# One product and one scan for both kinds of list members in a routing search

**Profile.** How to read it: one execution, slowest core, us unless ns; L and a number is a source line. 1 busy time by engine, 2 the same in 40 slices (tenths; PEclk the granted TensorE clock), 3 DMA queues, 4 the chain that set the end, 5 groups by cost and what they waited for, 6 DMA issues and landing times.

```text
span 811.2 us, 17725 instructions
## 1 busy us (share of the span) xinstructions
PE 778.0 (96%) x5989; PEld 741.8 (91%) x5989; DVE 458.0 (56%) x1136; ACT 465.5 (57%) x980; POOL 530.7 (65%) x500
## 2 busy tenths in 40 slices
PE   7999996399999999999999999999999999999997
PEld 6888885289999999999999999999999999999997
DVE  6999998785674576358535863585356523330001
ACT  5777775152774287428733873377337735863654
POOL 8888882577775278528852885288528863964563
PEclk9999998599999999999999999999999999999999
DMA  6776693230140041004000400040004004100000
GB/s 194 218 218 206 200 329 118 78 118 2 58 129 1 30 156 31 11 21 162 25 17 14 166 20 22 9 168 20 30 1 167 20 30 156 30 1 30 1 1 30
DMA packets 33739, 65.68 MB, mean 81 GB/s; under 512 B 4560, under 2 KB 20944, under 8 KB 33280
## 3 DMA queue, kind: packets, MB, share of 16 engines
q1 hardware_dynamic: 27072, 50.36, 18.9%
q0 software_dynamic: 3136, 9.64, 3.7%
q10 hardware_dynamic: 3456, 4.72, 1.6%
HBM read 55.26 MB, written 9.44 MB: 80 GB/s over the span
## 4 chain that ended last, share of the span: by engine, by line
PE 92%; DVE 3%; issue 2%; DMA 1%; POOL 1%; ACT 1%; SPq 0%; DVEq 0%; POOLq 0%; ACTq 0%
PE o_ps L1478 8%; PE o_ps L1480 8%; PE o_ps L1479 8%; PE m_ps L1458 6%; PE m_ps L1462 6%; PE m_ps L1466 6%; PE o_ps L1418 4%; PE m_ps L1400 3%; PE a_ps L640 3%; PE m_ps L1398 3%; PE o_ps L1420 3%; PE o_ps L1419 3%; PE m_ps L1401 3%; PE y_ps L607 3%; PE xr_ps L583 2%; PE y_ps L597 2%
## 5 line engine op out<-in xcount | busy, mean ns | idle before, releaser
L1094 POOL TENSOR_TENSOR t_lo<-whole,t_hi 128x384 fp32r<-128x384 f32 x190 | 212.8, 1122 | 85.8 <-ACT t_hi L1184 84.0
L1126 POOL TENSOR_TENSOR whole<-whole,below 128x384 f32<-128x384 f32 x126 | 137.1, 1088 | 129.8 <-ACT below L1203 129.3
L1478 PE MATMUL o_ps<-w_out_hi,t_hi 128*128 128x384 f32 x378 | 127.7, 338 | 0.3 <-POOL t_lo L1094 0.2
L1480 PE MATMUL o_ps<-w_out_hi,t_lo 128*128 128x384 f32 x378 | 126.5, 335 | 0.0
L1479 PE MATMUL o_ps<-w_out_low,t_hi 128*128 128x384 f32 x378 | 126.4, 334 | 0.0
L1458 PE MATMUL m_ps<-y_hi,w_in_hi 128*128 128x384 f32 x288 | 99.7, 346 | 0.0
L1462 PE MATMUL m_ps<-y_hi,w_in_low 128*128 128x384 f32 x288 | 96.6, 335 | 0.0
L1199 ACT ACTIVATE whole<-m_ps 128x384 f32<-128x384 f32 x96 | 47.1, 490 | 65.3 <-PE m_ps L1466 63.1
L1183 ACT ACTIVATE whole<-m_ps 128x384 f32<-128x384 f32 x48 | 23.6, 492 | 93.0 <-PE m_ps L1398 85.1
L1203 ACT ACTIVATE below<-below 128x384 f32<-128x384 f32 x128 | 67.3, 526 | 16.8 <-ACT below L1200 0.8
L1478 PEld LDWEIGHTS o_ps<-w_out_hi,t_hi 128*128 128x128 f32 x378 | 71.0, 188 | 1.4 <-issue 0.9
(11 more groups left out here) (278 smaller groups left out, 1880.6 us busy)
## 6 DMA issues: line engine op xcount, KB each, us to landing
w_raw<-w SPq DMA_DIRECT2D x16, 1536.0 KB, 6.8
f_in<-f_t SPq DMA_DIRECT2D x48, 96.0 KB, 2.4
k_in<-k_t SPq DMA_DIRECT2D x48, 96.0 KB, 2.6
q_in<-q_t SPq DMA_DIRECT2D x48, 96.0 KB, 2.4
v_in<-v_rows SPq DMA_DIRECT2D x24, 192.0 KB, 2.8
x_scratch<-x_row ACTq DMA_DIRECT2D x24, 192.0 KB, 2.6
w_in_raw<-w_in SPq DMA_DIRECT2D x1, 3072.0 KB, 11.1
w_out_raw<-w_out SPq DMA_DIRECT2D x1, 3072.0 KB, 21.3
```

Source lines behind the costliest of these rows:

```text
L1094: nc.gpsimd.tensor_tensor(t_lo[n % RING][:], whole[n % 3][:], t_hi[n % RING][:], ALU.subtract).then_inc(lo_made, 1)
L1126: nc.gpsimd.tensor_tensor(tile[:], tile[:], below[m % 2][:], ALU.subtract).then_inc(g_made, 1)
L1478: nc.tensor.matmul(o_ps[t][:], hi[:, rows], w_out_hi[:, m, :], start=(m == 0), stop=False)
L1480: ins = nc.tensor.matmul(o_ps[t][:], lo[:, rows], w_out_hi[:, m, :], start=False, stop=(m == MI - 1))
```

**Old kernel.**

| what | value |
|---|---|
| median of 3 runs | 812.57 us (812.31 to 813.05) |
| the profiled execution's own time | 813.0 us |
| its span | 811.2 us |
| PE busy | 778.0 us, 96% |
| PEld busy | 741.8 us, 91% |
| DVE busy | 458.0 us, 56% |
| ACT busy | 465.5 us, 57% |
| POOL busy | 530.7 us, 65% |
| PE in the chain that ended last | 92% |
| 172.9 to 757.0 us: PE busy | 584.0 of 584.1 us |
| 150.9 to 162.3 us: PE busy, its clock | 2.81 us, 0.50 of full speed |

**Task.**

```python
logits = x @ w_gate
order = np.argsort(-logits.flatten())
for idx in order:
    tok, e = (int(idx) // E, int(idx) % E)
    if assigned[tok] >= 0 or counts[e] >= cap:
        continue
    assigned[tok] = e
    counts[e] += 1
...
h = np.maximum(x[mask] @ w1[e], 0.0)
out[mask] = h @ w2[e]
...
h = x @ w_in
g = np.where(h > 0.0, h, alpha * (np.exp(np.minimum(h, 0.0)) - 1.0))
return (g @ w_out)
```

**Patch.** Sure members and ties are marked side by side in one tile, `picked`. One pair of products counts both (48 columns instead of 24), one scan over both carries the counts from tile to tile, so that the sure ones get the first places of the list and the ties the next. The product `offset_ps` and the scan `listed` are gone, and a place at or beyond `cap` falls out of the list. A search has one visit and one mark less, and the visit of the list's product stands at another place in PE's queue. In the first search the comparison with the line does not multiply by `open_tok`. The step that writes `own` comes after the list's marks in every search and has one operation more.

```diff
-    VISITS, MARKS = 2 * ROUNDS + 4, 3 * ROUNDS + 4
+    VISITS, MARKS = 2 * ROUNDS + 3, 3 * ROUNDS + 3
...
-                visits = {("h", 5): 0, ("h", 6): 1, ("y", 4): 2, ("g01", 0): 3}
+                visits = {("h", 5): 0, ("h", 6): 1, ("g01", 0): 2}
             elif start:
...
-                          ("g01", 0): 8, ("g", 2): 9, ("g", 4): 10, ("o", 0): 11, ("g", 6): 12, ("g", 7): 13, ("g", 8): 14, ("g", 9): 15}
+                          ("g01", 0): 8, ("g", 2): 9, ("g", 4): 10, ("o", 0): 11, ("g", 6): 12, ("g", 7): 13, ("o", 4): 14}
             else:
...
-                          ("h", 7): 8, ("y", 4): 9, ("y_end", 0): 10, ("y_end", 2): 11, ("g01", 0): 12, ("g", 3): 13, ("o", 0): 14, ("o", 2): 15}
+                          ("h", 7): 8, ("y", 4): 9, ("y_end", 0): 10, ("y_end", 2): 11, ("g01", 0): 12, ("g", 3): 13, ("g", 5): 14}
...
-                        nc.tensor.matmul(tie_ps[:, 0:tiles], not_before[:], tie_here[:], start=True, stop=True)
-                        ins = nc.tensor.matmul(tie_ps[:, tiles:2 * tiles], ones[:], tie_here[:], start=True, stop=True)
-                    elif at == 2:
-                        ins = nc.tensor.matmul(offset_ps, before[:], listed[:, tiles - 1:tiles], start=True, stop=True)
+                        hits = picked[:].rearrange("p a t -> p (a t)")
+                        nc.tensor.matmul(rank_ps[:, 0:2 * tiles], not_before[:], hits, start=True, stop=True)
+                        ins = nc.tensor.matmul(rank_ps[:, 2 * tiles:4 * tiles], ones[:], hits, start=True, stop=True)
...
+                if fresh:
+                    v.tensor_scalar(over_line[:, 0], best_here, t, None, ALU.is_ge)
+                    then(v.tensor_scalar(over_line[:, 1], best_here, t, None, ALU.is_gt))
...
+                def mark_picked():
+                    at_turn(picked[:, 1], first[:], ALU.is_equal, tie_at)
+                    if fresh:
+                        at_turn(picked[:, 0], first[:], ALU.is_equal, over_line[:, 1]).then_inc(hit_ready, 1)
+                        return
+                    then(at_turn(sure[:], first[:], ALU.is_equal, over_line[:, 1]))
+                    v.scalar_tensor_tensor(out=picked[:, 0], in0=own[:], scalar=turn_max[:, 0:1], in1=sure[:],
+                                           op0=ALU.is_equal, op1=ALU.add).then_inc(hit_ready, 1)
...
                 def take():
...
+                    then(v.tensor_scalar(sure[:], place_by[:, 1], float(cap), None, ALU.is_lt))
+                    then(v.tensor_tensor(sure[:], tie_earlier[:], sure[:], ALU.add))
+                    then(v.tensor_tensor(sure[:], sure[:], first[:], ALU.mult))
+                    then(v.tensor_tensor(own[:], own[:], sure[:], ALU.add))
...
                 if fresh:
-                    mark_ties()
...
+                    mark_picked()
+                    count_hits()
+                else:
+                    count_hits()
+                    mark_picked()
+                then(v.tensor_tensor(tie_earlier[:], tie_earlier[:], over_line[:, 1], ALU.add))
...
+                then(v.tensor_scalar(unpicked[:], picked[:], -4095.0, 4095.0, ALU.mult, ALU.add))
 
                 seen()
-                then(v.tensor_tensor_scan(carry[:], tie_ps[:, tiles:2 * tiles], consts["zero_t"][:], 0.0, ALU.add, ALU.add))
-                then(v.tensor_tensor(rank_at, carry[:], tie_ps[:, 0:tiles], ALU.add))
-                then(v.scalar_tensor_tensor(out=accept_at, in0=rank_at, scalar=need[:, 0:1], in1=tie_here[:], op0=ALU.is_lt, op1=ALU.mult))
-                then(v.tensor_tensor(member_at, accept_at, sure[:], ALU.add))
...
-                seen()
-                then(v.tensor_tensor(place[:], absent[:], offset_ps.to_broadcast([P, tiles]), ALU.add))
+                v.tensor_tensor(place_by[:].rearrange("p a t -> p (a t)"), rank_ps[:, 0:2 * tiles], unpicked[:].rearrange("p a t -> p (a t)"), ALU.add)
+                then(v.tensor_tensor_scan(carry[:].rearrange("p a t -> p (a t)"), rank_ps[:, 2 * tiles:4 * tiles], zero_pair[:], 0.0, ALU.add, ALU.add))
+                then(v.tensor_tensor(place_by[:], place_by[:], carry[:], ALU.add))
+                then(v.tensor_tensor(place[:], place_by[:, 0], place_by[:, 1], ALU.min))
                 bits = 6
...
-                if fresh:
-                    take()
+                take()
```

More of the change, by code:

```diff
@@ L848, in route_and_feed @@
     LIST_PARTS = 4
-    VISITS, MARKS = 2 * ROUNDS + 4, 3 * ROUNDS + 4
-    VISITS_FIRST, MARKS_FIRST = 2 * ROUNDS + 4, 3 * ROUNDS + 3 + LIST_PARTS
+    VISITS, MARKS = 2 * ROUNDS + 3, 3 * ROUNDS + 3
+    VISITS_FIRST, MARKS_FIRST = 2 * ROUNDS + 3, 3 * ROUNDS + 2 + LIST_PARTS
     def visits_till(r, n):
@@ L884, in route_and_feed @@
         sure = sb("sure", [P, tiles])
+        picked = sb("picked", [P, 2, tiles], BF16)
+        unpicked = sb("unpicked", [P, 2, tiles])
+        place_by = sb("place_by", [P, 2, tiles])
         first_rhs = sb("first_rhs", [P, tiles, 2 * TT, 2], BF16)
@@ L887, in route_and_feed @@
         turn_max = sb("turn_max", [P, 1])
-        tie_here = sb("tie_here", [P, tiles], BF16)
         tie_earlier = sb("tie_earlier", [P, tiles])
@@ L891, in route_and_feed @@
         tmp8 = sb("tmp8", [P, experts])
[L892 to L895, removed]
+        carry = sb("carry", [P, 2, tiles])
+        zero_pair = sb("zero_pair", [P, 2 * tiles])
         slot_hi = sb("slot_hi", [P, tiles], I32)
@@ L929, in route_and_feed @@
         sums_ps = r_ps[:, 128:128 + 2 * tiles * experts]
-        tie_ps = r_ps[:, 32:32 + 2 * tiles]
-        offset_ps = r_ps[:, 80:81]
+        rank_ps = r_ps[:, 256:256 + 4 * tiles]
         ids_ps = r_ps[:, 96:96 + 2 * TT]
@@ L942, in route_and_feed @@
         full = r_ps[:, 128:128 + experts]
-        rank, accept, taken, member, slot_lo = [r_ps[:, 136 + i * tiles:136 + (i + 1) * tiles] for i in range(5)]
+        slot_lo = r_ps[:, 136:136 + tiles]
         at_sixth = r_ps[:, 360:360 + tiles * 2 * TT].rearrange("p (t a) -> p t a", a=2 * TT)
@@ L952, in route_and_feed @@
         first_sums = m_ps[0][:, P + 8:P + 8 + 2 * experts]
-        first_tie, first_rank, first_accept, first_taken, first_member, first_slot_lo = [
-            m_ps[0][:, 160 + i * tiles:160 + (i + 1) * tiles] for i in range(6)]
+        first_tie, first_slot_lo = [m_ps[0][:, 160 + i * tiles:160 + (i + 1) * tiles] for i in range(2)]
         first_parts = m_ps[1][:, 0:2 * tiles * TT].rearrange("p (t a) -> p t a", a=2 * TT)
@@ L1330, in visit @@
                             if t and t % (tiles // LIST_PARTS) == 0:
-                                pe.wait_ge(hit_ready, marks_till(r, 3 * rounds + 4 + t // (tiles // LIST_PARTS)))
+                                pe.wait_ge(hit_ready, marks_till(r, 3 * rounds + 3 + t // (tiles // LIST_PARTS)))
                                 pe.sem_inc(pe_turn, 1)
@@ L1602, in search @@
                 lim = first_limit if fresh else limit
-                sums_at, tie_at, rank_at, accept_at, taken_at, member_at, slot_at = (
-                    (first_sums, first_tie, first_rank, first_accept, first_taken, first_member, first_slot_lo) if fresh else
-                    (sums, tie, rank, accept, taken, member, slot_lo))
+                sums_at, tie_at, slot_at = (first_sums, first_tie, first_slot_lo) if fresh else (sums, tie, slot_lo)
                 ways = consts["ways"]
@@ L1656, in search @@
                 best_here = best[:] if fresh else best_ps
-                v.scalar_tensor_tensor(out=over_line[:, 0], in0=best_here, scalar=t, in1=open_tok[:], op0=ALU.is_ge, op1=ALU.mult)
-                then(v.scalar_tensor_tensor(out=over_line[:, 1], in0=best_here, scalar=t, in1=open_tok[:], op0=ALU.is_gt, op1=ALU.mult))
+                if fresh:
+                    v.tensor_scalar(over_line[:, 0], best_here, t, None, ALU.is_ge)
+                    then(v.tensor_scalar(over_line[:, 1], best_here, t, None, ALU.is_gt))
+                else:
+                    v.scalar_tensor_tensor(out=over_line[:, 0], in0=best_here, scalar=t, in1=open_tok[:], op0=ALU.is_ge, op1=ALU.mult)
+                    then(v.scalar_tensor_tensor(out=over_line[:, 1], in0=best_here, scalar=t, in1=open_tok[:], op0=ALU.is_gt, op1=ALU.mult))
                 both = [P, 2, tiles, experts]
@@ L1661, in search @@
                 v.tensor_tensor(held_over[:], held[:].unsqueeze(1).to_broadcast(both), over_line[:].unsqueeze(3).to_broadcast(both), ALU.mult).then_inc(hit_ready, 1)
-                def mark_ties():
-                    v.scalar_tensor_tensor(out=tie_here[:], in0=first[:], scalar=turn_max[:, 0:1], in1=tie_at, op0=ALU.is_equal, op1=ALU.mult).then_inc(hit_ready, 1)
-                def take():
-                    then(v.tensor_tensor(taken_at, tie_earlier[:], accept_at, ALU.add))
-                    then(v.tensor_tensor(taken_at, taken_at, first[:], ALU.mult))
-                    then(v.tensor_tensor(own[:], own[:], taken_at, ALU.add))
@@ L1672, in keep_out, with at_turn @@
[L1672 to L1676, removed]
```

(33 more changed lines are left out.)

**Estimate beforehand.** The prediction took PE to bound the kernel from the first expert on; 812.6 - 0.5 (first search) - 0.7 (removed products) + 10.5 (waits) = 821.9 us, lowered to 821.0 us, range 810.6 to 826.0.

**Outcome.** Change in run time: +1.6%.

The changed kernel took 825.9 us (median of 4 runs, 824.1 to 826.2), the kernel before 812.6 us on the same chip. The ratio is 1.0158, 95% interval 1.0146 to 1.0169, so it is 13.3 us slower. The range of 810.6 to 826.0 us holds the time near its upper end. The profiled execution of the first session took 824.1 us.

The account below looks back on a forecast made before the run.

Parts of the forecast that it names:

- Why the chain stayed long: Later searches: DVE operations reading only SBUF wait for GpSimd, boundaries about 0.98 us apart; list marks near 374.0, PE there 372.1.
- The wait of 1.9 us: Later searches, list's product moved forward behind g5: PE waits 1.9 us for DVE in each of five searches.
- the sixth: The sixth search's wait of PE at the list's product: perhaps 1 us, making 10.5 us in all.
- The removed product: Each of the seven later searches loses one small product, about 0.1 us of PE each: 0.7 us in all.
- The first search: In front of everything: DVE's chain to slot_hi 1.3 us shorter, at most 0.75 us reaching PE, 0.5 us taken as gain.
- a missed boundary: Later searches: one missed boundary of GpSimd less would halve PE's waits, so 821 was said instead of 821.9 us.
- The way to the other side: Later searches: addition and minimum do not wait for GpSimd, no visit stalls, first search gives 1.3 us: 810.6 us; faster 0.20.

**Why the prediction was right, and which terms were mis-sized.**

**The main cause.** The change cost 13.3 us (825.9 against 812.6) because it put the list's product nearly 5 us earlier into PE's queue (behind g5 instead of o2 in five experts), while DVE had its marks ready only 2.0 us ahead of the old place, and its chain from the counting product to the marks became only 1.2 us shorter (6.6 us instead of 7.8 in the fourth search). PE, which bounds the kernel at 96% busy, waited 9.8 us for these marks in six searches. With the visit put back alone the kernel took 813.9 us.

**Why the chain stayed long** was predicted and held. In the traces nearly every DVE operation of this chain whose tensor inputs all lie in SBUF lasts until GpSimd's running operation ends, if one runs (the one exception, with its input in SBUF and its output in PSUM, took 0.17 us). The new chain had four of them in a row between the product and the marks (addition, minimum, slot_hi and the comparison with `third`), where there had been three, and GpSimd's operations follow one another every 0.98 us. They took 0.55, 0.92, 0.93 and 0.99 us in the fourth search, where the ones that read PSUM took about 0.2 us. The proof is the run in which the later searches keep the places, their minimum and slot_hi in PSUM: same visits, one operation more, 1.57 us instead of 4.00 us for that part of the chain, and 813.1 us. The Trainium skill, page "SBUF — State Buffer", section "Who interferes with whom", says that a DVE instruction with two SBUF inputs contends with a GpSimd instruction that reads SBUF, that tensor_scalar can do so too, and that the second to issue blocks fully; the traces agree with these rules, with 0.92 us for the minimum (two SBUF inputs) and 0.93 us for slot_hi (a tensor_scalar) against 0.19 us each once they read PSUM. The wait of 1.9 us predicted for each of five searches was 1.8 to 1.9 us in all five; the sixth, put at 1 us, was 0.5 us. That the whole wait hangs on the place shows in the run with the visit 1.56 us later: 1.9 us of waits in all, 815.7 us.

**The removed product.** Its worth was put at 0.7 us for seven searches. That holds where PE does not stop: from the first expert's first product on PE is busy for 634.0 us in the kernel before, and for 633.2 and 633.3 us with the visit put back and with the places in PSUM. In the changed kernel it is 634.2 us, and so again with the visit 1.56 us later (634.3 us), where the six stops are short. So the changed kernel gave the 0.8 us back: each of its six stops costs about 0.15 us beyond the wait itself, an estimate from these 0.9 us. The prediction had no such term.

**The first search: the wrong sign.** The chain to slot_hi was expected 1.3 us shorter and became 1.2 us shorter (2.09 against 3.30 us). Of this 0.5 us was to reach PE, and instead the first expert started 0.3 us later (171.87 against 171.58). The step that failed took w2's landing as fixed at 169.05 and the rows as landing earlier when asked earlier. w1, w2 and the rows share the DMA engines, which moved about 370 to 430 GB/s from 160 to 167 us in both traces. The rows asked 1.2 us earlier took bytes from w2, which landed 12.9 us behind the request for w1 instead of 12.0. The Trainium skill, page "DMA: Bandwidth & Descriptors", section "Queues, rings and completion order", says that a DMA engine takes packets from its queues in turn; the traces agree as far as they go, since what one of them gets the other lands later by. And the rows gained nothing: in all nine traces with w2 asked right behind w1 the last of them landed 13.3 to 13.4 us behind the request for w1, with the gather asked at 163.6 us as before, at 162.4 us, or held by 0.8 us. With w2 asked only after the rows they were all there by 167.9 us, each gather 3.0 to 3.1 us behind its own request. That the rows became even 0.2 us later (170.6 against 170.4) fits something that the change itself did: it put DVE's write of the expert's number, for which the loads wait, behind other operations, 0.94 to 0.96 us behind the first mark in every trace of the changed code and 0.73 to 0.74 us in the two of the old one. So the loads went out 0.2 us later. No run moved that write back.

**Two waits that the prediction did not have.** In the first expert PE waited 0.7 us for the marks in `picked` and 0.3 us for the marks of a round of digits. The first was readable beforehand: `picked[:, 0]` now depends on two operations with both inputs in SBUF, which took 0.90 and 0.92 us there, where the mark had hung on one that read PSUM.

**The size.** The prediction's sum gave 9.3 us of loss and it then said 8.4, taking off for a missed boundary that didn't come. The trace of 824.1 us is 11.2 us longer than the one before: 9.8 us of waits for the list's marks (10.5 predicted), 1.0 us for the other two, 0.3 us from the start instead of -0.5, 0.9 us at the stops, less 0.8 us for the removed products. The remaining 2 us to the median belong to a term that no step had, the scatter, and it comes at least in part from the same waits. In the traced execution of 826.2 us PE's clock was twice back at half: from 171 to 174 us after 1.9 us of idle before the first rows, and at 297 to 300 us after a wait of 1.9 us for the list's marks. The first left it 0.6 us behind the other trace, the second cost it 1.6 us more. That this explains every slow execution isn't shown: the other executions between 825.0 and 826.2 us have no trace, and with eight more of the idle products that PE runs before the first rows the times still ran from 824.1 to 826.1 us. The forecast had the sign and the mechanism by its own steps; that 825.9 us lies inside the range, 0.1 us under its upper end, is luck, since the scatter of 3 us alone is wider than that.

**The way to the other side** (addition and minimum do not wait, 810.6 us) was named rightly as what decides. Made true by PSUM tiles it gave 813.1 us and not 810.6, because the first search gave nothing (its trace starts the first expert 0.5 us later, where 1.3 us of gain had been assumed) and 1.0 us of waits stayed.

**What to carry to other kernels.**

When a chain on DVE has to meet a fixed place in PE's queue beside a busy GpSimd, count the operations whose inputs all lie in SBUF and give each a full GpSimd operation, here 0.98 us; one operand in PSUM took that away here, and was worth more than a shorter chain. Move a visit forward only by the slack that the trace shows at it (here it was 2.0 us, from DVE's marks at 374.95 to the product near 376.9, and the visit moved by nearly 5). A stop of the bounding engine costs more than its wait: count something for the restart (here about 0.15 us), and look at its clock behind the stop. A transfer that is asked earlier lands earlier only if the DMA engines have room: with them full, look at which of the others will land later, and at what the change does to the operation for which the big loads wait.

**What the runs showed of the hardware.**

- The moment when PE's clock rose to full speed behind the first search varied between executions: at about 165.0 us before, 165.9 us in one and about 164 us in the other trace of the changed kernel, 167 us with the visit put back, although PE's work began at 159.0 to 160.3 us in all of them. The number of idle products is fixed, so an early rise ends them early: with the rise at 164 us PE then stood idle for 1.9 us, with the rise at 167 us for 0.5 us.
- In the traces with 1.8 to 2.0 us of idle PE before rows of the first expert (four kernels) the clock fell to 0.50 some 0.9 to 1.3 us after PE had begun again, and stayed there for about 3 us. In those with 0.5 to 1.1 us it did not fall.
- Behind the waits of 1.8 to 1.9 us for the list's marks it fell once (to 0.50 at about 297.2 us, 0.7 us after PE had begun again) and stayed at 1.00 behind the other fourteen in the three traces that have them. So a stop of that length can cost the clock and need not.
